# Idle matmuls between the mixing product and the inter-chunk product in the last two chunks of an mLSTM head stage

## The edit

A new step, `pad`, stands in PLAN ahead of `inter` in chunks 4 and 5 of the first batch. Only TensorE acts on it: it waits until the state for this chunk is made and then issues 8 (chunk 4) or 14 (chunk 5) matmuls with 256 columns into the unused half of the PSUM bank `ps_update`, whose result nobody reads. `fill` now takes the number of column groups from the tile that it is given; its earlier calls come out as they were.

```diff
@@ head_chunk(c)
     steps += [("weigh", 0, c + 1, 1)] if c < NC - 1 else []
     steps += [("z", 0, c - 2, c - 1)] if c > 1 else []
+    steps += [("pad", 0, c, 8 + 6 * (c - NC + 2))] if c >= NC - 2 else []
     steps += [("inter", 0, c), ("values", 0, c), ("lift", 0, c)]
@@ TensorE
             def fill(n, o):
 
                 for _ in range(n):
-                    pe.matmul(o.rearrange("p (i t) -> p i t", i=WARM), warm,
-                              warm.unsqueeze(1).broadcast_to((P, WARM, P)), start=True, stop=True)
+                    pe.matmul(o.rearrange("p (i t) -> p i t", t=P), warm,
+                              warm.unsqueeze(1).broadcast_to((P, o.shape[-1] // P, P)), start=True, stop=True)
@@ TensorE's walk of PLAN
                     update(b, *a)
                 elif kind == "columns":
                     turn_decays()
+                elif kind == "pad":
+
+
+                    pe.wait_ge(state_made, a[0])
+                    fill(a[1], ps_update[:, 256:512])
                 elif kind == "fill":
```

## The computation

```python
B, H, S, D = 4, 8, 768, 40                      # batch, heads, sequence, head size
for t in range(S):                              # per (batch, head)
    m_new = max(f[t] + m, i[t])
    C = exp(f[t] + m - m_new) * C + exp(i[t] - m_new) * outer(v[t], k[t])
    n = exp(f[t] + m - m_new) * n + exp(i[t] - m_new) * k[t]
    y[t] = sigmoid(o[t]) * (C @ q[t]) / max(abs(n @ q[t]), 1)
    m = m_new
x = y.reshape(B, S, H * D)                      # 4 x 768 x 320
u = x + (x^T @ U @ V)^T                         # mixing along the sequence, rank 32
out = u + relu(u @ w_ch1) @ w_ch2               # 320 -> 1280 -> 320
```

## The kernel as it stood

| | |
|---|---|
| median of 3 runs | 386.19 us (383.24 to 386.21) |
| the profiled execution's own time | 385.81 us |
| its span, first to last instruction | 384.1 us |
| mean granted TensorE clock | 0.955 |
| TensorE matmul busy | 362.5 us (94% of the span) |
| VectorE, ScalarE, GpSimd busy | 183.0, 139.1, 95.2 us |
| chain that ended last, by engine | PE 81%, issue 6%, POOL 5%, DVE 3%, ACT 3%, DMA 1% |

### Its profile

How to read it: one execution, slowest core, us unless ns; L and a number is a source line. 1 busy time by engine, 2 the same in 40 slices (tenths; PEclk the granted TensorE clock), 3 DMA queues, 4 the chain that set the end, 5 groups by cost and what they waited for, 6 DMA issues and landing times.

```text
span 384.1 us, 7611 instructions
## 1 busy us (share of the span) xinstructions
PE 362.5 (94%) x3093; PEld 328.1 (85%) x3093; DVE 183.0 (48%) x382; ACT 139.1 (36%) x353; POOL 95.2 (25%) x117
## 2 busy tenths in 40 slices
PE   6889748979999999999999999999999999999997
PEld 5678626769999988989999988989999989999996
DVE  6458994473544445265346334455425423531321
ACT  4545830644334261244415441334415211320310
POOL 4146554231432114133143014233232000000000
PEclk9658995989999999999999999999999999999999
DMA  6887996433533536053454353350310001000000
GB/s 182 268 286 251 310 244 173 138 106 102 173 125 118 154 99 198 19 159 99 154 159 138 101 180 116 90 159 17 109 53 1 2 17 36 0 19 17 19 17 34
DMA packets 23641, 44.58 MB, mean 116 GB/s; under 512 B 3048, under 2 KB 12888, under 8 KB 23608
## 3 DMA queue, kind: packets, MB, share of 16 engines
q1 hardware_dynamic: 23608, 44.11, 37.7%
HBM read 40.01 MB, written 4.09 MB: 115 GB/s over the span
## 4 chain that ended last, share of the span: by engine, by line
PE 81%; issue 6%; POOL 5%; DVE 3%; ACT 3%; DMA 1%; SPq 0%; POOLq 0%; DVEq 0%
PE ps_mlp L927 9%; PE ps_mlp L929 9%; PE ps_mlp L928 9%; PE ps_mlp L908 8%; PE ps_mlp L910 7%; PE ps_mlp L909 7%; PE ps_scores L790 6%; PE ps_y L802 4%; PE ps_mlp L914 4%; PE ps_mlp L913 3%; PE ps_mlp L873 3%; PE ps_y L820 2%; PE ps_y L829 2%; POOL kept_sb L603 2%; PE ps_mlp L894 1%
## 5 line engine op out<-in xcount | busy, mean ns | idle before, releaser
L1128 DVE SCALAR_TENSOR_TENSOR h_lo<-ps_mlp,h_hi 128x384 fp32r<-128x384 f32 x80 | 44.5, 556 | 70.7 <-ACT h_hi L689 70.7
L689 ACT ACTIVATE h_hi<-ps_mlp 128x384 fp32r<-128x384 f32 x80 | 39.1, 489 | 96.8 <-PE ps_mlp L914 96.8
L927 PE MATMUL ps_mlp<-w_down_hi,h_hi 128*128 128x320 f32 x230 | 73.4, 319 | 0.6 <-DVE ut_lo L1123 0.4
L928 PE MATMUL ps_mlp<-w_down_lo,h_hi 128*128 128x320 f32 x230 | 70.8, 308 | 0.0
L929 PE MATMUL ps_mlp<-w_down_hi,h_lo 128*128 128x320 f32 x230 | 70.7, 308 | 0.0
L908 PE MATMUL ps_mlp<-ut_hi,w_up_hi 128*128 128x384 f32 x160 | 57.9, 362 | 2.2 <-DVE u_rows L1117 2.0
L910 PE MATMUL ps_mlp<-ut_hi,w_up_lo 128*128 128x384 f32 x160 | 54.2, 339 | 0.0
L909 PE MATMUL ps_mlp<-ut_lo,w_up_hi 128*128 128x384 f32 x160 | 54.1, 338 | 0.0
L619 POOL TENSOR_TENSOR y_sb<-y_sb,den 128x320 f32<-128x320 f32 x24 | 17.3, 723 | 127.4 <-DVE den L1095 127.4
L683 ACT ACTIVATE probs<-g_max,gate_cols 128x128 f32<-128x128 f32 x144 | 45.4, 391 | 0.6 <-POOL g_max L580 0.5
L927 PEld LDWEIGHTS ps_mlp<-w_down_hi,h_hi 128*128 128x128 f32 x230 | 43.1, 188 | 1.7 <-DVE ut_lo L1123 1.0
(11 more groups left out here) (97 smaller groups left out, 529.5 us busy)
## 6 DMA issues: line engine op xcount, KB each, us to landing
qk<-qk_heads SPq DMA_DIRECT2D x24, 448.0 KB, 4.4
g_max<-gate_rows SPq DMA_DIRECT2D x18, 512.0 KB, 3.7
kv<-kv_rows SPq DMA_DIRECT2D x24, 324.0 KB, 4.6
o_sb<-o_rows SPq DMA_DIRECT2D x8, 480.0 KB, 4.1
out<-out_sb SPq DMA_DIRECT2D x24, 160.0 KB, 1.8
faded<-state_decays SPq DMA_DIRECT2D x40, 80.0 KB
scratch<-w_down SPq DMA_DIRECT2D x5, 320.0 KB, 6.4
g_max<-w_up SPq DMA_DIRECT2D x4, 320.0 KB, 6.8
```

Source lines behind the costliest of these rows:

```text
L689: act.activation(out_ap, in_ap, func).then_inc(mlp_hi, 1)
L927: pe.matmul(o, h_hi[:, m, ts], w_down_hi[:, m], start=(m == 0), stop=False)
L928: pe.matmul(o, h_hi[:, m, ts], w_down_lo[:, m], start=False, stop=False)
L1128: dve.scalar_tensor_tensor(out=h_lo[:, m], in0=bank(use, BT), scalar=0.0, in1=h_hi[:, m].bitcast(F32), op0=ALU.max, op1=ALU.subtract).then ...
```

## Timing with the edit

The edit saved 0.63% of the run time.

| | before | after |
|---|---|---|
| median of 20 runs each | 385.06 us (381.13 to 386.66) | 382.47 us (379.14 to 386.74) |
| ratio | | 0.9937, 95% interval 0.9909 to 0.9964 |
| profiled execution: its own time, its span | 385.81, 384.1 us | 382.35, 380.6 us |
| mean granted TensorE clock | 0.955 | 0.967 |
| TensorE matmul busy | 362.5 us | 361.6 us |

The changed kernel is 0.6% faster: 2.6 us by the medians. It issues 22 more matmuls, and yet TensorE is busy 0.9 us less, because others became shorter. The ratios leave out the executions that lie more than 1.5% above the fastest of their kernel, which cuts off much of before where its fastest one was exceptionally fast (378.77 and 378.67 us), so the table of the experiments gives medians and means of all executions beside them.

The account below looks back on a forecast made before the run. The prediction took TensorE's waits for VectorE's copy, with the clock falling in the second, as the bound. Products 2.2 plus transposes 0.4 make 2.6 us, about 2.2 net after a discount: 386.2 to 384.0 us, range 381.8 to 386.4.

Parts of the forecast that it names:

- What bounds the place: First batch, before chunk 4's and 5's inter-chunk products: TensorE waits 1.62 and 2.80 us for VectorE's copy; pads shorten neither.
- That the clock is what moves: Chunk 5's 2.80 us wait: the clock falls there (mean 0.75), products behind take about twice as long; pads may hold it.
- The price of the pads: Waits of chunks 4 and 5: eight pads take 1.3 us of 1.62, fourteen 2.3 us of 2.80, so they should fit.
- The sum: Behind chunk 5's wait: three products shorten by 0.44 + 0.86 + 0.92 = 2.2 us, transposes by some 0.4, together 2.6 us.
- The discount: Wait for chunk 5's gated result: the clock may still fall there, a few microseconds later; leaves about 2.2 us net.
- That the gain lasts to the end: After chunk 5's products: a chain and then dense TensorE work follow, so the gain should last to the kernel's end.
- The way to the other side: Mixing and first dense products: the clock falls later, fourteen pads at half speed outlast the 2.80 us wait; about 389 us.

## Afterwards

### Why the prediction was right

The main cause of the measured 2.6 us (385.06 to 382.47 us, ratio 0.9937) is that TensorE's clock no longer falls to half in the wait ahead of the inter-chunk product of chunk 5. With the fourteen idle matmuls of that chunk alone the kernel took 381.39 us where the kernel before took 383.89 on the same chip; with the eight of chunk 4 alone it took 383.68. In all five traces with idle matmuls there (fourteen in three, 28 in one, five in one) the stretch from that product to the last mixing sum took 6.84 us; in the two traces without them and with the long wait left in it took 9.52 and 9.37 us. Nor is it a matter of the profiled executions alone: the mean clock is 0.963 over 58 executions of the kernel before and 0.976 over 32 of the changed one, about 10 us less at half speed in each of some 382 us (an estimate from these means).

- **What bounds the place.** The prediction said that the wait is for VectorE's copy and that the pads don't shorten it. The copy still ends the wait after the change; with 28 pads, which outlast it, the product came 0.98 us later. The product did start 0.64 us earlier in the new trace than in the old one, but 0.44 us of that lie ahead of chunk 4.
- **That the clock is what moves.** The prediction said that the wait lets the clock fall, and that the pads hold it up. It read this from a mean clock of 0.75 in a wait of 2.80 us without matmuls. The stretch from 53.9 to 69.6 us of the changed kernel is at 1.00, where the kernel before was at 0.50 from about 56 to 66 us. The Trainium skill (TensorE: Matmul & The Clock Gate, "What's actually happening") puts it that activity releases the throttle; by that rule matmuls whose result nobody reads serve as well as others, and the traces agree: 1.00 over the wait with them, 0.75 without.
- **The price of the pads.** Bounds of 1.3 us for eight and 2.3 us for fourteen were given, from four larger matmuls in 1.33 us; they took 1.21 and 1.93 us, inside the waits. The bounds were loose: by the difference of the two groups one pad more takes 0.12 us, and not 0.17. They hold at full clock only. With the fourteen alone, in a trace whose clock had fallen before them, they took 2.55 us and held the product back by 0.48 us.
- **The sum.** Three products: 0.44 + 0.86 + 0.92 = 2.2 us predicted, 1.09 - 0.65, 1.94 - 1.08 and 2.08 - 1.16 measured, the same. For the transposes 0.4 us were estimated, 2.6 us in all; the stretch from them to the last mixing sum shortened by 0.46 us, and the whole by 9.52 - 6.84 = 2.68 us.
- **The discount.** 0.4 us were taken off for a clock that still falls a few microseconds later. In both traces of the change none fell there, though TensorE idled 1.89 and 1.87 us in the next wait; it did fall there, after 1.88 us, in the trace with 28 pads and in one without pads in which VectorE's other work was moved behind its copy. The result, 2.6 us by the medians, is nearer to the sum without the discount, but 0.4 us is less than its interval can tell. The absolute time, forecast at 384.0 us, came out at 382.47: 1.1 of these 1.5 us are the time of the kernel before, 386.19 us as the median of three executions and 385.06 as that of twenty, and the rest is the discount.
- **That the gain lasts to the end.** It does: from the last mixing sum on, the two traces differ by 0.18 us in all. A second fall is in both, after another idle stretch (1.98 us before, 1.97 us after the change): from about 83 to 87 us in the kernel before and from about 79 to 83 us in the changed one.
- **The way to the other side.** The slower case was a fall that comes all the same, only later, over the mixing. It did not come with fourteen pads. With 28 the trace shows it (clock 0.55 from 65 to 72 us) and the kernel took 383.69 against 383.89 us: by these medians the gain was lost, partly because the pads ended 1 us too late. But the case priced at 389 us was far too dark, since the fall over the mixing cost about 1.6 us there (20.43 us from the last mixing sum to the next batch, 18.87 in the changed kernel, each with one more fall in it).

What stays open is in what share of its executions the kernel before falls here, as the mean clock doesn't say where a fall lies. Nor do the falls explain all of the scatter: 35 executions of the kernel before range from 378.77 to 388.1 us, so the fastest needed no pads to be fast, and an execution of the changed kernel with a mean clock of 0.996 took 383.93 us, where one with 0.982 took 380.91.

### What to carry to other kernels

Where a wait of TensorE shows a mean clock between 0.5 and 1.0 and the products behind it take twice their usual time, the wait costs more than its length: here 2.7 us of slow products behind a wait of 2.8 us. Idle matmuls that ended before the wait did gave that back here at no cost of their own; size them by the wait that the trace shows and leave a margin, since fourteen that ended 0.64 us early gained 2.6 us, while 28 that overran the wait by 1 us showed no gain, and fourteen that met a clock already at half overran it by 0.5 us. Pad the wait in which the clock falls, and compare the duration of one stretch between traces, because the spans of single executions differ by more than the whole gain. The mean clock over many executions then tells whether the profiled ones were typical.

### What the runs showed of the hardware

- The clock did not fall at the same place in each trace. With chunk 5's pads only it fell in the wait of chunk 4 (idle 2.31 us); with five pads it stayed at 1.00 through a wait of 2.50 us at the same step. The length of the last idle stretch alone did not decide it. The Trainium skill says that the point of a transition varies between runs of one kernel (TensorE: Matmul & The Clock Gate, "What's actually happening"). Between runs of one kernel this case's traces don't show it, as only the changed one was traced twice and there the three stretches from chunk 4's product to the next batch agree to 0.01 us, but the mean clocks do show that executions of one kernel differ: from 0.938 to 0.987 over 35 executions of the kernel before.
- The falls last differently long: about 10 us in the kernel before (56 to 66 us), some 7 us with chunk 5's pads only (50 to 57 us), with chunk 4's only (57 to 64 us) and with 28 pads (66 to 73 us), and about 3 us near 80 us, where dense products follow (0.50 from 79.5 to 82.4 us in the changed kernel). What sets the length is not shown.
- One fall more or less moves a single span by 1 to 3 us: the one behind the long wait cost 2.7 us, and with five pads, where the fall near 80 us was missing as well, the stretch to the next batch took 17.65 us instead of 18.87, and the span was 379.2 us.
